# The first expert's first 128 slots are computed while the last group is routed, and its next 128 come by one-hot products

### What does this kernel compute?

```python
h = x @ w_in                                   # 1536x384 @ 384x2048
sp = np.where(h > 20.0, h, np.log1p(np.exp(np.minimum(h, 20.0))))
x = (h * np.tanh(sp)) @ w_out                  # back to 384
logits = x @ w_gate                            # 8 experts
expert_idx = np.argmax(logits, axis=1)
gate_w = softmax(logits)[arange(N), expert_idx]
for i in range(N):                             # slots in order of the tokens
    e = expert_idx[i]
    if counts[e] < capacity:
        disp[e, counts[e]] = x[i]; pos[i] = counts[e]; counts[e] += 1; keep[i] = True
h = np.maximum(np.einsum('ecd,edf->ecf', disp, w1), 0.0)     # 384 -> 1024
y = np.einsum('ecf,efd->ecd', h, w2)                         # 1024 -> 384
out[i] = gate_w[i] * y[expert_idx[i], pos[i]]                # where keep[i]
```

### What was edited?

The scatters of the first three groups are awaited inside the last group, and the first 256 slots of expert 0, as far as they hold tokens, are loaded then. The first 128 of them are transposed and split (`first_rows`), and go through the up matmuls in eight steps: one at the end of the body, six before the last group's slots are computed, one after (`first_up`). `shift` counts the tokens that expert 0 already has; if fewer than 128, the last group's tokens for it are moved up to slot 128 and later. `next_rows` makes the transposed second 128 slots on TensorE: the rows already loaded by the identity, plus the last group's 384 rows by a one-hot matrix `hot` (12 plain float32 matmuls). `first_expert` then does down for the first 128 slots, up and down for the second 128. Expert 0's up matmuls thus have 128 columns each and not 256. The slots of the other experts are still scattered and reloaded; the reload comes in two pieces (256 and 128 slots).

```diff
@@ body_schedule
+        if g == NG - 1 and i == HELD:
+            out.append(("held",))
+        if g == NG - 1 and i == FIRST_ROWS:
+            out.append(("first_rows",))
+        if n == NG * NF1:
+            out.append(("first_up", 0))
@@ tail_schedule
-    out = [("choice", g), ("hi", 0, 4), ("hi", 0, 5), ("lo", 0, 4), ("place", g, NT)]
-    out += [("scatter", T + j) for j in range(TG)]
-    out += [("count",), ("lo", 0, 5), ("split", 0, 6), ("split", 0, 7)]
+    out = [("choice", g), ("hi", 0, 4), ("lo", 0, 4)] + [("first_up", f) for f in range(1, NF2 - 1)]
+    out += [("count",), ("place", g, NT), ("first_up", NF2 - 1), ("next_rows",)]
+    out += [("scatter", T + j) for j in range(TG)] + [("most",)]
+    out += [("first_hidden", i) for i in range(NF2 // 2)]
+    out += [("split", 0, i) for i in range(5, 8)]
     out.append(("experts",))
@@ SyncE
-            load_expert(0)
+            load_expert(0, 0)
+            load_expert(0, 1)
+            sp.wait_ge(s_h, (NG - 1) * NF1)
             for i in range(2 * TG):
+                sp.wait_ge(s_sc[i], 16 * (2 if i < TG else 1))
+            load_slots(0, 0, SB).then_inc(s_early, 16)
+            load_expert(1, 0)
+            load_expert(1, 1)
+            for i in range(TG, 2 * TG):
                 sp.wait_ge(s_sc[i], 16 * (NG // 2))
...
+            load_slots(1, 0, SB).then_inc(s_xs[1], 16)
+            sp.wait_ge(s_te2, 1)
+            load_slots(0, 0, SB).then_inc(s_xs[0], 16)
...
@@ VectorE, place(g), last group only
+                    vec.scalar_tensor_tensor(sh[:, E + 1:E + 2], counted[:, 0:1], sh[:, E:E + 1], sh[:, 0:1], ALU.is_le,
+                                             ALU.mult).then_inc(s_sx, 1)
...
+                    vec.scalar_tensor_tensor(e0, oh[:, g % 2, :, 0], sh[:, E + 1:E + 2], e0, ALU.mult, ALU.add
+                                             ).then_inc(s_sx, 1)
...
+                    for j in range(TG):
+                        vec.tensor_scalar(hot[:, j], c_("lane"), rc[:, 6, j:j + 1], None, ALU.is_equal
+                                          ).then_inc(s_hot, 1)
@@ TensorE
+            def first_up(f):
...
+                for kc in range(KC):
+                    for a, b in parts:
+                        last = mm(two(f // 2)[:, f % 2], w[a][:, kc, f * P:(f + 1) * P], xe1[b][:, kc],
+                                  start=(kc == 0 and a == b), stop=(kc == KC - 1 and a == 1))
+                last.then_inc(s_eh1, 1)
+
+            def next_rows():
...
+                for kc in range(KC):
+                    rows = slice(kc * P, (kc + 1) * P)
+                    mm(b0[:, rows], xs[:, 0, 1, rows], ident, start=True, stop=False)
+                    for j in range(TG):
+                        pe.wait_ge(s_hot, j + 1)
+                        last = mm(b0[:, rows], xa[:, g % 2 * TG + j, rows], hot[:, j], start=False, stop=(j == TG - 1))
+                last.then_inc(s_te2, 1)
+
+            def first_expert():
+
+                pe.sem_inc(s_te, SB)
...
+                for f in range(NF2):
+                    if f % 2 == 0:
+                        pe.wait_ge(s_hl1, f // 2 + 1)
+                        pe.wait_ge(s_lo, 4 + f // 2 + 1)
+                    for a, b in parts:
+                        last = mm(b5[:, 0:DM], hs[a][:, f, 0:P], w[b][:, f],
+                                  start=(f == 0 and a == b), stop=(f == NF2 - 1 and a == 1))
+                last.then_inc(s_ey, 1)
+                pe.wait_ge(s_xe, SB)
+                for f in range(NF2):
+                    for kc in range(KC):
+                        for a, b in parts:
+                            last = mm(two(f // 2)[:, f % 2], w_up[a][:, kc, f * P:(f + 1) * P], xe[b][:, 0, kc, P:2 * P],
+                                      start=(kc == 0 and a == b), stop=(kc == KC - 1 and a == 1))
+                    last.then_inc(s_eh, 1)
+                rows_in(1)
+                for f in range(NF2):
+                    if f % 2 == 0:
+                        pe.wait_ge(s_hl, f + 2)
+                    for a, b in parts:
+                        last = mm(b2[:, 0:DM], hs[a][:, f, P:2 * P], w[b][:, f],
+                                  start=(f == 0 and a == b), stop=(f == NF2 - 1 and a == 1))
+                last.then_inc(s_ey, 1)
+                skip_last_slots()
```

More of the change, by code:

```diff
@@ L57 @@
 CHOICE, PLACE = 2, 5
+HELD, FIRST_ROWS = 10, 13
 def gate_of(T):
@@ L78, in constants @@
     }
+    tab["lane"] = np.tile(P + np.arange(P), (P, 1))
     tab["first"] = np.tile(np.arange(E, 0, -1), (P, 1))
@@ L215, in build @@
         rt = sb("rt", [P, 6, TG, E])
-        rc = sb("rc", [P, 6, TG])
+        rc = sb("rc", [P, 7, TG])
+        sh = sb("sh", [P, E + 2])
+        adj = sb("adj", [1, E])
         oh = sb("oh", [P, 2, TG, E])
@@ L280, in build @@
         xe = [sb(f"xe_{part}", [P, 2, KC, CAP], FP32R, at=place) for part, place in (("hi", e_m), ("lo", e_in))]
+        xe1 = [sb(f"xe1_{part}", [P, KC, P], FP32R, at=e_a) for part in ("hi", "lo")]
+        hot = sb("hot", [P, TG, P], at=e_a)
+        assert 4 * SC * ROW <= 2 * 4 * KC * GN
         assert e_x[0] <= x_end and e_in[0] <= out_at[0] and e_out[0] <= m_at[0] and e_m[0] <= a_at[0]
-        assert e_a[0] <= end
+        assert e_a[0] <= nc.sbuf_usable_end and end <= nc.sbuf_usable_end
         CH = WN // 4
@@ L293, in build, with two @@
         up_bank = [b3, b4, A0, A1]
+        def two(i):
+            return up_bank[i][:, 0:2 * P].rearrange("p (f t) -> p f t", f=2)
         BOTH = (NG - 1) * NF1
@@ L312, in build @@
         CNT = DM + 64
+        held = b5[:, CNT:CNT + E]
+        counted = b5[:, CNT + E:CNT + 2 * E]
         s_cst, s_tab = sem("const_in"), sem("level_table_in")
@@ L351, in build @@
         s_xs = [sem(f"slots_in{i}") for i in range(2)]
+        s_xs3 = [sem(f"last_slots_in{i}") for i in range(2)]
+        s_early, s_held, s_lim, s_zsh = (sem("early_slots_in"), sem("held_counted"), sem("shift_ready"),
+                                         sem("shift_zero"))
+        s_sx, s_hot = sem("shift_step"), sem("slot_onehot")
+        s_te1, s_xh1, s_xe1 = sem("first_slots_transposed"), sem("first_slotsT_hi"), sem("first_slotsT_ready")
+        s_eh1, s_er1, s_hl1 = sem("first_slots_h"), sem("first_slots_relu"), sem("first_slots_h_lo")
+        s_te2 = sem("next_slots_transposed")
         s_te, s_xe = sem("slots_transposed"), sem("slotsT_ready")
@@ L403, in load_qkv, with load_expert, load_slots @@
                 sp.dma_start(vt[:, T % 2].rearrange("p h d -> p (h d)"), v_in[:, T]).then_inc(s_v[T % 2], 16)
[L405 to L412, removed]
+            def load_expert(e, m):
+                if e == 0:
+                    sp.wait_ge(s_xt, NT)
+                else:
+                    sp.wait_ge(s_lo, 8 * e - 4 * (1 - m))
+                dst = stage[m][:].rearrange("p (c n) -> p c n", c=(KC, NF2)[m])
+                sp.dma_start(dst, (w1, w2)[m][e].rearrange("(c p) n -> p c n", p=P)).then_inc(s_w[m], 16)
+            def load_slots(e, c0, c1):
+                rows = disp[e * CAP:(e + 1) * CAP, :].rearrange("(c p) n -> p c n", p=P)
+                return sp.dma_start(xs[:, e % 2, c0:c1], rows[:, c0:c1])
             def clear(i):
@@ L444, in _ @@
                 load_qkv(T)
-            load_expert(0)
+            load_expert(0, 0)
+            load_expert(0, 1)
+            sp.wait_ge(s_h, (NG - 1) * NF1)
             for i in range(2 * TG):
-                sp.wait_ge(s_sc[i], 16 * (NG // 2))
[L448 to L457, removed]
+                sp.wait_ge(s_sc[i], 16 * (2 if i < TG else 1))
[3 more added lines that the diff above has]
+            for i in range(TG, 2 * TG):
+                sp.wait_ge(s_sc[i], 16 * (NG // 2))
+            load_slots(1, 0, SB).then_inc(s_xs[1], 16)
+            sp.wait_ge(s_te2, 1)
+            load_slots(0, 0, SB).then_inc(s_xs[0], 16)
+            for e in range(2):
+                load_slots(e, SB, SC).then_inc(s_xs3[e], 16)
+            for e in range(2, E):
+                load_expert(e, 0)
+                load_expert(e, 1)
+                sp.wait_ge(s_yo, (e - 1) * SC)
+                sp.wait_ge(s_te, (e - 1) * SB)
+                sp.wait_ge(s_te3, e - 1)
+                sp.wait_ge(s_tk, e - 1)
+                load_slots(e, 0, SB).then_inc(s_xs[e % 2], 16)
+                load_slots(e, SB, SC).then_inc(s_xs3[e % 2], 16)
             for i in range(2):
@@ L465, in _ @@
             nc.gpsimd.memset(ohs[:, 0, 0], 0.0).then_inc(s_pad, 1)
+            nc.gpsimd.memset(sh[:], 0.0).then_inc(s_zsh, 1)
             nc.gpsimd.memset(far[:, 0:DM + 1], 0.0).then_inc(s_far, 1)
@@ L484, in _ @@
                         pool.wait_ge(s_init, 16 * INITS)
+                    if g == NG - 1:
+                        pool.wait_ge(s_early, 16)
                     pool.wait_ge(s_row, g + 1)
@@ L618, in split, with first_hidden @@
                 nc.scalar.activation(wts[e % 2][m][0][:, part], stage[m][:, part], ACT.Copy).then_inc(s_hi, 1)
```

(168 more changed lines are left out.)

### What did one profiled run look like?

How to read it: one execution, slowest core, us unless ns; L and a number is a source line. 1 busy time by engine, 2 the same in 40 slices (tenths; PEclk the granted TensorE clock), 3 DMA queues, 4 the chain that set the end, 5 groups by cost and what they waited for, 6 DMA issues and landing times.

```text
span 484.5 us, 8937 instructions
## 1 busy us (share of the span) xinstructions
PE 432.3 (89%) x3440; PEld 403.7 (83%) x3440; DVE 335.9 (69%) x656; ACT 244.6 (50%) x484; POOL 136.3 (28%) x112
## 2 busy tenths in 40 slices
PE   2577799999999999999999999706999999999993
PEld 1355488999889999889999999606999999999993
DVE  1586779887886766876667887643867867877831
ACT  3182567766564546555465676511553553563420
POOL 0520212314314423125333474140023023113112
PEclk9797999999999999999999999955999999999998
DMA  8999663730023030200160010019367667568100
GB/s 289 411 351 391 225 191 117 271 93 2 18 76 110 35 93 1 86 9 35 37 241 0 3 49 1 1 61 350 120 215 251 217 207 257 204 197 287 50 31 31
DMA packets 31477, 68.00 MB, mean 140 GB/s; under 512 B 2612, under 2 KB 22092, under 8 KB 31040
## 3 DMA queue, kind: packets, MB, share of 16 engines
q1 hardware_dynamic: 24640, 53.09, 32.4%
q10 hardware_dynamic: 4480, 9.49, 5.1%
q0 software_dynamic: 2304, 4.74, 2.6%
HBM read 55.47 MB, written 14.19 MB: 144 GB/s over the span
## 4 chain that ended last, share of the span: by engine, by line
PE 80%; DMA 7%; DVE 5%; issue 4%; ACT 1%; POOL 1%; POOLq 0%; SPq 0%; ACTq 0%; DVEq 0%
PE acc L1270 21%; PE bank L1253 20%; PE bank L1315 7%; PE acc L1315 7%; DMA xs<-dispatched 6%; PE bank L1302 5%; PE bankA L1302 5%; PE bankA L1230 3%; PE bankA L1168 2%; PE bankA L1150 2%; PE bankA L1253 2%; PE bankA L1152 1%; PE acc L1282 1%; DMA nl<-in_f_logit 1%; PE bank L1204 1%
## 5 line engine op out<-in xcount | busy, mean ns | idle before, releaser
L479 POOL TENSOR_SCALAR mu<-mu 128x384 f32<-128x384 f32 x64 | 79.9, 1248 | 179.9 <-ACT mu L601 179.9
L869 DVE TENSOR_TENSOR g_raw<-mh,ml 128x384 f32<-128x384 f32 x64 | 36.0, 562 | 48.7 <-ACT ml L609 48.3
L1270 PE MATMUL acc<-w_out_hi,g_hi 128*128 128x392 f32 x192 | 65.7, 342 | 0.7 <-DVE g_lo L882 0.5
L959 DVE TENSOR_TENSOR w_lo<-stage,w_hi 128x768 fp32r<-128x768 f32 x64 | 59.7, 954 | 8.6 <-ACT w_hi L618 8.6
L1270 PE MATMUL acc<-w_out_hi,g_lo 128*128 128x392 f32 x192 | 65.2, 340 | 0.0
L1270 PE MATMUL acc<-w_out_lo,g_hi 128*128 128x392 f32 x192 | 65.2, 340 | 0.0
L1253 PE MATMUL bank<-xT_hi,w_in_hi 128*128 128x384 f32 x177 | 64.5, 365 | 0.6 <-issue 0.5
L498 POOL DMA_INDIRECT out<-xa,tok x24 | 28.6, 1190 | 128.4 <-DVE xa L990 112.5
L1253 PE MATMUL bank<-xT_lo,w_in_hi 128*128 128x384 f32 x177 | 59.5, 336 | 0.0
L1253 PE MATMUL bank<-xT_hi,w_in_lo 128*128 128x384 f32 x177 | 59.4, 336 | 0.0
L611 ACT ACTIVATE g_hi<-g_raw 128x384 fp32r<-128x384 f32 x64 | 33.6, 525 | 44.1 <-DVE g_raw L869 44.1
(11 more groups left out here) (164 smaller groups left out, 1045.1 us busy)
## 6 DMA issues: line engine op xcount, KB each, us to landing
stage<-in_moe_w SPq DMA_DIRECT2D x16, 1536.0 KB, 7.6
qkk<-in_qk SPq DMA_DIRECT2D x12, 704.0 KB, 5.3
dispatched<-far SPq DMA_DIRECT2D x4, 1158.0 KB, 10.8
xs<-dispatched SPq DMA_DIRECT2D x8, 579.0 KB, 7.6
vt<-in_v SPq DMA_DIRECT2D x12, 384.0 KB, 4.6
w_in_raw<-in_moe_w_in ACTq DMA_DIRECT2D x4, 768.0 KB, 9.3
w_turned<-in_moe_w_out_turned ACTq DMA_DIRECT2D x1, 3072.0 KB, 17.7
w_out_raw<-in_moe_w_out ACTq DMA_DIRECT2D x2, 1536.0 KB, 16.5
```

Source lines behind the costliest of these rows:

```text
L479: nc.gpsimd.tensor_scalar(mu[:, n % 2], mu[:, n % 2], E20, None, ALU.min).then_inc(s_um, 1)
L869: vec.tensor_tensor(g_raw[:, (n - 1) % GR], mh[:, (n - 1) % 2], ml[:, (n - 1) % 2], ALU.mult).then_inc(s_g, 1)
L959: vec.tensor_tensor(lo[:, part], stage[m][:, part], hi[:, part].bitcast(FP32), ALU.subtract).then_inc(s_lo, 1)
L1270: last = mm(acc_bank[j][:, 0:WO], gT[a][:, n % GR, j * P:(j + 1) * P], w[b][:, f], start=(f == 0 and a == b), stop=(f == NF1 - 1 and a == 1))
```

### How long did it take before?

| | before |
|---|---|
| median of 3 runs | 486.23 us |
| profiled execution | 486.32 us, span 484.5 us |
| TensorE busy | 432.3 us (89%) |
| VectorE busy | 335.9 us (69%) |
| ScalarE busy | 244.6 us (50%) |
| GpSimd busy | 136.3 us (28%) |

### Faster or slower?

New time over old: 0.9942, so faster.

The changed kernel took 481.87 us (median of 14 runs, 480.55 to 487.12) against 485.94 us before (median of 14 runs): ratio 0.9942, 95% interval 0.9921 to 0.9962. It is faster by 4 us, where 10 us were forecast.

A forecast was written before the change was run, and what follows sets the result against it. TensorE was taken to bound the kernel almost everywhere except the last group's routing wait. Expert 0 ending 11 us earlier, less 1 us for branches and VectorE's added work, gave 476 us, range 470 to 490 us.

The forecast's parts named there:

- The price of a 128-column matmul: Expert 0's up matmuls: 110 ns each at 128 columns, taken from transposes of that shape; 256 columns take 120 ns.
- condition for a slower kernel: Fifteen groups of nine 128-column matmuls: at 213 ns or more each, 14 us added, 490 us; chance of slower 0.30.
- The routing: Last group, before expert 0's first down: slots near 321 us, 4 us later than before; one-hot products end near 324.
- The first down: Expert 0's first 128 slots, after the one-hot products: weights' low parts and a down pass of 4.2 us, ending at 328.5.
- the forecast at expert 0's end: After the first down: second up, 8 us, to 336.5; transposes and second down to 341.5, 11 us before 352.74.
- that an earlier expert 0 is an earlier end: From expert 0 to the kernel's end: the 11 us gained, less 1 us, carried into the forecast time of 476 us.

### Why the time fell by 4 us and not by 10

The change made the kernel faster, 481.87 us against 485.94 us, because TensorE no longer waits for the last group's scatter and reload (13.7 us before): up matmuls of expert 0 and one-hot products fill that time, and expert 0 ends 8 us earlier in the trace, at 344.8 instead of 352.7 us. It gained 4 and not 8 us because expert 2's slots are loaded too late: VectorE scales expert 0's second result, which frees their place, only behind its row of weight splits for expert 1. With four of these splits moved ahead of the second up and the other four behind one relu of it each, on ScalarE and VectorE alike, and nothing else changed, the kernel took 477.16 us (ratio to before 0.9833, against 0.9942).

- **The price of a 128-column matmul: right.** The prediction took 110 ns from the transposes of that shape; 36 take 4.0 us at full clock, 111 ns. Its condition for a slower kernel, 213 ns or more each, did not come at full clock. It came at half clock: with the second half of expert 0 taken from a reload instead of from one-hot products, the 72 matmuls of the second up took 15.6 us at a granted clock of 0.50, and the kernel took 495.25 us, 2% longer than before the change.
- **The routing: right.** The slot numbers were forecast near 321 us and the one-hot products' end near 324; they came at 320.3 and 323.6. (Single executions differ here: in the profiles of the experiments the slot numbers came between 320.4 and 323.8 us.)
- **The first down: mis-sized.** It was to end at 328.5 us and ended at 331.9. One microsecond was left for branches. The jump at the body's end, over code that this data does not use, took TensorE's sequencer 3.49 us, and the test behind it 0.8 us; TensorE stood still for 2.4 us, its granted clock fell (0.50 from 326.1 to 329.1 us), and the first nine matmuls ran at 1.2 GHz, so that the down took 5.86 us instead of 4.17. The jump was in the kernel before too (3.31 us), hidden by the routing wait that the change removes. With that code left out on TensorE the down started at once and took 4.19 us. This term is the whole difference to the forecast at expert 0's end (344.8 against 341.5 us). The Trainium skill, Runtime: NRT & Kernel Launch, section Instruction fetch mechanics, says that a taken branch to a page outside the fetched window stalls for a fetch; the 3.49 us agree with that, and no run here measured the fetch itself.
- **The step that failed most: that an earlier expert 0 is an earlier end.** The prediction carried expert 0's gain to the end of the kernel unchanged and looked at no load behind expert 1. In the trace 3.1 of the 8 us are lost after expert 0: TensorE waits 2.8 us for expert 2's slots, 0.8 us for VectorE, and the six transposes and the down behind take 6.3 instead of 5.0 us at a clock that has fallen (0.50 in the transposes). That is 4.9 us; the kernel before had 0.8 us of waits for slots there, and 0.7 us more between TensorE's last matmul and the span's end, which leaves about the 3.1. With the splits moved, TensorE needs 122.8 us from expert 0's last matmul to its own last, 128.0 with the splits as they were, and 124.2 before the change. The load is issued at 349.2 us, 4.5 us after the matmuls it seems to hang on, because ScalarE idles 11.3 us and VectorE 6.6 us before the second up's first relu, while splits that could run then stand behind those relus in program order. The same splits hold up expert 2's second weights, which SyncE asks for just ahead of the slots (348.3 us): the slots then take 8.0 us to land, and 4 us when they were asked for ahead of these weights.
- **The two losses are not two gains.** Without the jump, and nothing else changed, the kernel took 482.16 us (ratio 0.9932, interval 0.991 to 0.9955), no measurable gain, and with the splits moved as well 477.14 us, the same as with the splits alone. In the traces TensorE's lead at expert 0's end is in part (1.0 of 2.5 us left at the end) or wholly lost again behind it, in waits of 0.3 to 0.8 us for slots and for VectorE and in matmuls at a lower clock. So of the 6 us between forecast and result, the order of ScalarE's and VectorE's splits is shown to be worth 5; the jump is shown to delay the first down, but that it delays the end is not shown.
- **Changing the order of the loads instead** (expert 2's slots ahead of its second weights) gave 480.47 us, ratio 0.9894 (0.9859 to 0.9928): the wait moved to expert 3's slots, 1.86 us. Whether it gains anything over the changed kernel stays open.

### What carries over to other kernels?

When work is pulled forward on the bounding engine, follow the next buffers as well: which engine frees them, and what stands ahead of that instruction in its program order. A row such as a scaling of 0.54 us at 348.3 us can hold up a load of 8 us, and the bounding engine then waits for what it gained. Look also at what the old wait had hidden (here a jump of 3.5 us), and price the clock together with every wait that is left.

### What did the runs show that was not expected?

A jump at the end of a long conditional body took 3.3 to 3.7 us on TensorE in every profile that had it, while the short compare-and-branches ahead of the body took 0.07 to 0.09 us, and VectorE's jump at the same place 0.05 us. And with the second half of expert 0 taken from a reload, a stretch in which TensorE was busy throughout, nearly all of it with 128-column matmuls (15.73 of 15.80 us), stayed at a granted clock of 0.50 from end to end; the same matmuls in the changed kernel, where the engine came to them at full clock, ran at 1.00. Why it stayed low stays open.

The same load took half as long when only its place among the loads was changed: expert 2's slots landed in 8.0 us when they were asked for 0.9 us behind expert 2's second weights, and in 4 us when they were asked for ahead of them.
